# Laying out the decays of unit u+2 ahead of the wait for the state of unit u

### What does this kernel compute?

```python
mag = np.sqrt(a_re * a_re + a_im * a_im)
scale = np.minimum(mag, 0.999) / (mag + 1e-06)
a_re_n, a_im_n = (a_re * scale, a_im * scale)
for t in range(S):
    ar, ai = (a_re_n[:, :, t, :, None], a_im_n[:, :, t, :, None])
    new_re = ar * S_re - ai * S_im
    new_im = ar * S_im + ai * S_re
    kv = np.einsum('bhd,bhe->bhde', k[:, :, t], v[:, :, t])
    S_re, S_im = (new_re + kv, new_im)
    y[:, :, t] = np.einsum('bhd,bhde->bhe', q[:, :, t], S_re)
...
x = attn_out.transpose(0, 2, 1, 3).reshape(B * S, H * D)
x = _moe_ref(x=x, **moe_kwargs)
return _moe2_ref(x=x, **moe2_kwargs)
```

### What does the change do?

ScalarE's order within a unit is new. `guess_inverse(u+1)` and `place_decays(u+2)` stand at its head, then the two copies of k rows, `squares(u+2)` and `magnitude(p)`; the wait for state and y comes behind them. For a unit that opens a batch the layout, the squares and their sum stay where they were. The decays `a` of the next piece are squared at the end of a unit, one unit ahead, and VectorE adds those squares after its first scan step. TensorE sums the squares of u+2 behind y of u, in place of the `keep_warm` matmuls; these stay, two instead of four, where no sum stands and u+6 is still a unit.

```diff
@@ -149,6 +149,7 @@
 
     kept = lambda u: u - u // NCH
     passes_on = lambda u: u % NCH < NCH - 1
+    opens_batch = lambda u: u % NCH == 0
     span = lambda p: slice(p % NCH * STEPS, min(p % NCH * STEPS + STEPS, MID))
     hi_of = lambda u: mem.x[:, u, 0, :, :]
     lo_of = lambda u: mem.x[:, u, 1, :, :]
@@ -432,13 +433,13 @@
                 a, p = u + 1, u + NCH + 1
                 product(p, 0)
                 sums(p, 0)
+                if p + 1 < UNITS:
+                    add_squares_of_a(p + 1)
                 product(p, 1)
                 mask(u, 0)
                 sums(p, 1)
                 mask(u, 1)
                 product(p, 2)
-                if p + 1 < UNITS:
-                    add_squares_of_a(p + 1)
                 sums(p, 2)
                 product(p, 3)
                 sums(p, 3)
@@ -550,6 +551,7 @@
                 squares(u)
             guess_inverse(0)
             magnitude(NCH + 1)
+            square(NCH + 2)
 
             for u in range(UNITS):
                 p = u + NCH + 2
@@ -559,21 +561,24 @@
                         act.wait_ge(y_done, u)
                     nc.scalar.activation(krow[:, part, :, :], pairs(bank), ACT.Copy).then_inc(k_rows, 1)
 
+                if u + 1 < UNITS and not opens_batch(u + 1):
+                    guess_inverse(u + 1)
+                if u + 2 < UNITS and not opens_batch(u + 2):
+                    place_decays(u + 2)
                 if passes_on(u):
                     place_k_rows(RE, kt_re)
-                if u + 1 < UNITS:
+                    place_k_rows(IM, kt_im)
+                if u + 1 < UNITS and opens_batch(u + 1):
                     guess_inverse(u + 1)
-                if passes_on(u):
-                    place_k_rows(IM, kt_im)
                 if u >= 2:
                     place_logits(u - 2)
+                if u + 2 < UNITS and not opens_batch(u + 2):
+                    squares(u + 2)
                 if p < UNITS:
-                    square(p)
+                    magnitude(p)
                 if u:
                     act.wait_ge(x_back, u)
                     nc.scalar.activation(hi_of(u - 1), xt, ACT.Copy).then_inc(xhi_placed, 1)
-                if p < UNITS:
-                    magnitude(p)
                 if u + 2 >= UNITS:
                     n = u + 2 - UNITS
                     act.wait_ge(weights_in, 32)
@@ -590,9 +595,11 @@
                         own = slice(hh * ROW, (hh + 1) * ROW)
                         copied = nc.scalar.activation(wide[own, :, :, hh, :], state[own, 1 - u % 2, :, :, :], ACT.Copy)
                     copied.then_inc(wide_ready, 1)
-                if u + 2 < UNITS:
+                if u + 2 < UNITS and opens_batch(u + 2):
                     place_decays(u + 2)
                     squares(u + 2)
+                if p + 1 < UNITS:
+                    square(p + 1)
             act.wait_ge(x_back, UNITS)
             nc.scalar.activation(hi_of(UNITS - 1), xt, ACT.Copy).then_inc(xhi_placed, 1)
             place_logits(UNITS - 2)
@@ -666,7 +673,7 @@
                 for h in range(1, H, 2):
                     last = score(h)
                 last.then_inc(scored, 1)
-                if u + 1 < UNITS:
+                if u + 1 < UNITS and (u == 0 or opens_batch(u + 1)):
                     sum_squares(u + 1)
                 if passes_on(u):
                     turn_k(IM, kt_im)
@@ -700,8 +707,10 @@
                         last = nc.tensor.matmul(yb[:, h * D:(h + 1) * D], sc[:, h, :], vn[:, u % 3, h, :],
                                                 start=c == 0, stop=c == 0 or h % 2 == 1)
                 last.then_inc(y_done, 1)
-                if u + NCH < UNITS:
-                    for n in range(4):
+                if u + 2 < UNITS and not opens_batch(u + 2):
+                    sum_squares(u + 2)
+                elif u + NCH < UNITS:
+                    for n in range(2):
                         keep_warm(sc_a)
             turn_x(UNITS - 1)
             logits(UNITS - 2)
```

### Where does the old version spend its time?

The page is one execution under the profiler, slowest core; times in us unless marked ns, Lnnn a source line. Parts: engine busy times, 40 slices in busy tenths (PEclk is TensorE's granted clock), DMA queues, the critical chain, the costliest instruction groups (busy, mean ns, idle before and its releaser), DMA issues. The chain is left out here.

```text
span 2569.3 us, 41296 instructions
## 1 busy us (share of the span) xinstructions
PE 2368.6 (92%) x14170; PEld 2237.0 (87%) x14171; DVE 1161.4 (45%) x2533; ACT 747.6 (29%) x1293; POOL 188.1 (7%) x176
## 2 busy tenths in 40 slices
PE   0398888999999999999999999999999999599998
PEld 0266666789999999999999999999999999488897
DVE  6787888554443333333333333333333322665543
ACT  4465666441112112111112111112112122344322
POOL 0000000000101101101101001011011000022221
PEclk9888889889999999999999999999999999699999
DMA  3012121110000000000000000000000011434210
GB/s 125 24 44 88 31 87 42 46 37 25 25 0 25 25 0 24 24 0 24 3 21 24 0 24 24 0 24 24 0 24 25 0 44 38 143 117 133 80 38 21
DMA packets 44717, 96.81 MB, mean 38 GB/s; under 512 B 4101, under 2 KB 26651, under 8 KB 44640
## 3 DMA queue, kind: packets, MB, share of 16 engines
q1 hardware_dynamic: 40672, 84.97, 9.7%
q0 software_dynamic: 3968, 10.82, 1.3%
HBM read 161.83 MB, written 10.81 MB: 67 GB/s over the span
## 5 line engine op out<-in xcount | busy, mean ns | idle before, releaser
L991 PE MATMUL bank<-x_parts,w_hi 128*128 (+1 forms) x3072 | 783.7, 336 | 0.1
L876 ACT ACTIVATE h_hi<-bank 128x384 fp32r<-128x384 f32 x512 | 250.2, 492 | 1250.6 <-PE bank L991 1250.5
L991 PEld LDWEIGHTS bank<-x_parts,w_hi 128*128 128x128 f32 x3072 | 554.5, 188 | 0.2 <-DVEq L913 0.2
L945 DVE SCALAR_TENSOR_TENSOR h_lo<-bank,h_hi 128x384 fp32r<-128x384 f32 x512 | 284.1, 557 | 577.4 <-ACT h_hi L876 577.4
L991 PE MATMUL bank<-x_parts,w_lo 128*128 (+1 forms) x1536 | 514.0, 335 | 0.0
L1003 PE MATMUL bank<-w_hi,h_hi 128*128 128x384 f32 x1536 | 513.3, 334 | 0.0
L1003 PE MATMUL bank<-w_hi,h_lo 128*128 128x384 f32 x1536 | 513.1, 334 | 0.0
L1003 PE MATMUL bank<-w_lo,h_hi 128*128 128x384 f32 x1536 | 513.0, 334 | 0.0
L965 DVE SCALAR_TENSOR_TENSOR mixed<-bank,gate,mixed 128x384 f32 (+1 forms) x336 | 207.7, 618 | 442.5 <-PE bank L1003 442.5
L991 PEld LDWEIGHTS bank<-x_parts,w_lo 128*128 128x128 f32 x1536 | 289.1, 188 | 0.0
L1003 PEld LDWEIGHTS bank<-w_lo,h_hi 128*128 128x128 f32 x1536 | 288.3, 188 | 0.0
(11 more groups left out here) (199 smaller groups left out, 2071.3 us busy)
## 6 DMA issues: line engine op xcount, KB each, us to landing
routed_w_raw<-in_moe_w SPq DMA_DIRECT2D x64, 1536.0 KB, 6.8
w_raw<-in_moe_w SPq DMA_DIRECT2D x32, 768.0 KB, 6.0
q_k<-in_qk SPq DMA_DIRECT2D x24, 512.0 KB, 3.6
decay<-in_a SPq DMA_DIRECT2D x20, 528.0 KB, 5.0
v_rows<-in_v SPq DMA_DIRECT2D x24, 192.0 KB, 2.4
mixed_rows<-mixed SPq DMA_DIRECT2D x4, 1152.0 KB, 4.6
decay<-in_a SPq DMA_DIRECT2D x4, 432.0 KB, 4.2
routed_x<-mixed_rows,gather_now POOLq DMA_INDIRECT x31, 3.1
```

What stands on the lines that cost most here:

```text
L876: nc.scalar.activation(h_parts[par][0][:, c, :], h_bank[c], ACT.Relu).then_inc(h_hi, 1)
L945: nc.vector.scalar_tensor_tensor(out=h_parts[par][1][:, c, :], in0=h_bank[c], scalar=0.0, in1=h_parts[par][0][:, c, :].bitcast(F32), op0=A ...
L991: last = nc.tensor.matmul(h_bank[c].rearrange("p (u s) -> p u s", u=SUB), w1_parts[half][w][:, k, c * PT:(c + 1) * PT], mem.x[:, bass.ds(b ...
```

### What were the times without the change?

| | |
|---|---|
| median of 3 runs | 2570.36 us (2568.89 to 2571.2) |
| span of the profiled execution | 2569.3 us |
| PE, DVE, ACT busy over the span | 2368.6, 1161.4, 747.6 us |
| DVE busy in 250 to 300 us | 43.44 of 50 us |
| ACT busy in 250 to 300 us | 30.48 of 50 us |
| PE busy in 250 to 300 us, granted clock | 44.28 of 50 us, 0.86 |
| DVE busy in 500 to 550 us | 29.19 of 50 us |
| PE busy in 500 to 550 us, granted clock | 45.71 of 50 us, 0.97 |
| ACT copies y of two successive units at | 254.18 and 275.42 us |
| the same of two late units at | 502.64 and 517.28 us |

### What happened to the run time?

The kernel now needs 2.3% less time.

The changed kernel took 2511.74 us (four runs, 2509.34 to 2515.88) against 2570.78 us for the kernel before in the same series; the ratio is 0.9771 with a 95% interval of 0.9757 to 0.9785. That is 59.0 us less, where 46 was forecast.

A forecast was written before the change was run, and what follows sets the result against it. VectorE was taken to bound the scanning units, with TensorE busy 45.71 of 50 us in the late ones. 2570.4 us less 42 (scanning) and 4 (late) gave 2524 us, 2511 to 2543 in 8 of 10 cases.

The forecast's parts named there:

- the direction: Whole kernel: the change makes it faster, chance 0.94; within 0.2% 0.03, slower 0.03.
- the scanning term: Units where VectorE still scans: 49.4 us of wait for the square of `a` goes, some 7 us comes back, 42 us gained.
- the late term: Late units: VectorE's wait for the inverse goes but becomes waiting for scores; 0 to 1 us a unit, 4 us gained.
- The bound of the scanning units: Scanning units: VectorE, busy 43.44 of 50 us, sets their length; about 20.5 us should fall to about 17.5.
- some 7 us for new waits: Scanning units: taken off the gain for old sum and guess around batch openings, waits for the inverse and delayed k rows.
- the other side of the same loop: Scanning units: ScalarE's waits of 57.4 us for the state and 55.5 us for the sum are not added to the gain.
- The strongest way to the other side: Without fillers TensorE runs at low clock and sets 24 units of 21 us or more: about 2580 us; slower 0.03.

### Why the direction and the scanning term were right, and the late term too small

The change made the kernel 59.0 us faster (2570.8 to 2511.7 us), where 46 were forecast: 42 in the scanning units, in which VectorE still scans decays, and 4 in the late ones. The main cause is the removal of one wait. Before, VectorE stood still for 49.4 us in fifteen scanning units until ScalarE had squared `a`, because that square came behind a loop over the wait for the new state, the layout and squares of the decays, TensorE's sum and the guess of the inverse. With `a` squared one unit ahead and nothing else changed, that wait was 1.7 us, ordinary scanning units were 17.9 us long instead of some 20.6, y of unit 17 (the first without a scan) was copied at 426.8 us instead of 466.7, and the kernel took 2528.1 us, 42.7 less than before. With the layout and the sum moved and `a` squared in its old place it took 2525.0 us, because that opens the same loop and gives the late units their gain as well. The two gains overlap and can't be added.

- **The bound of the scanning units was named rightly.** The prediction said that VectorE, busy for 43.44 of 50 us, bounds them, and that a unit would come down to about 17.5 us. It came down to 17.9, with VectorE busy for 17.59 us of it.
- **The term of 42 us for the scanning units was right**: 40.0 us were measured. It was the wait of 49.4 us less some 7 us for new waits. New waits did come: after the change the inverse cost VectorE 4.6 us and the scores 5.6, where neither cost it anything in the same part of the kernel before (110 to 440 us).
- **That ScalarE's waits for the state and for the sum are the other side of the same loop, and are not to be added, was right.** The proof is that the halves of the change do not add there: squaring `a` ahead alone gave 39.9 us in the scanning units, moving layout and sum alone 26.9, both together 40.0. In ordinary units either half was enough (17.9 us each); only around the openings of batches, where layout and sum stay where they were, and ahead of the first unit was the square needed.
- **The term for the late units was mis-sized: 4 us forecast, 17.6 measured** (88.7 to 71.2 us from unit 17 to the last). The prediction argued that TensorE was busy for 45.71 of 50 us (500 to 550 us), so that VectorE would wait for scores in place of the inverse, and counted 0 to 1 us a unit. That exchange happened (scores 18.9 to 21.6 us of wait, inverse 20.4 to none). Two things were missed. First, the stretch that was read reaches over only the last four of the six intervals between late copies of y. These gained 6.1 us, 1.8 in each of the two units that ran at full clock before too: in one of them TensorE was busy for 13.00 of 14.60 us before, the rest being a wait for ScalarE's squares, and for 12.90 of 12.90 in a late unit after. Second, the two intervals ahead of that stretch gained 11.5 us, and little of that was work: TensorE took 35.3 us from the end of y of unit 17 to that of unit 19 before and 24.0 after, of which 3.6 were four fillers, 1.3 a wait for VectorE, and 6.3 the low clock (19.20 us at a granted clock of 0.65 of full speed for the matmuls that took 12.88 after at 1.00, and 12.94 at 1.00 in the old order with the gap ahead of them filled).
- **All of the late gain comes from the moved layout and sum.** With both moved and `a` squared in its old place the late part was 71.2 us, with `a` squared ahead alone 87.7. The sum also stands where the fillers stood: with four fillers kept behind it the late part was 75.9 us, so 4.8 of the 17.6 us went with their removal. The new order on ScalarE needs the new place of the sum: with the sum back behind the scores the kernel took 2585.2 us and the late part 92.3, both worse than before the change, since ScalarE then waits for the sum before it lays out the decays and copies k's rows, and TensorE waits for those rows in the same unit.
- **The strongest way to the other side did not come about, though its first half did.** The prediction feared that without the fillers TensorE would run at the lower clock and set a unit's length. Its granted clock fell, from 0.88 to 0.77 up to unit 17, but VectorE still bounded the units. With four fillers kept the clock was 0.91, ordinary scanning units were 17.9 us as without them, and the kernel took 2524.6 us, 12.9 more. The fear was right for another order: with the sum back in its old place a unit was 24.9 us long at a clock of 0.57, and 17.4 to 17.9 at 0.90 to 1.00.

The forecast of 2524 us was 12 us too high; its late term alone was 13.6 us short. The measured time lies 0.7 us inside the lower end of the stated range. One thing stays open. How much of the late gain is due to the clock in other executions was not settled: with one late gap filled the runs of the old order fell into two groups some 15 us apart.

### What carries over to other kernels?

When an engine waits for a cheap operation at the end of a long loop over other engines, take that one operation ahead first; here it alone gave 42.7 us, and all the rest of the change 16.4 more. Before a stage is called full because an engine is busy there, look at every unit of the stage and not at one stretch of it, and take out of the busy time the fillers and what a low clock adds; then look whose wait the remaining idle time is. Setting an operation at the head of an engine's order holds up all that stands behind it: here it paid only with its input made ready a unit earlier, and cost more than it brought without.

### What did the runs show of the hardware?

- The granted clock of TensorE differs from unit to unit within one kernel, and the same matmuls last 2.05 us (half of the scores) or 1.98 us (the sum) at a granted clock of 1.00, which is 2.4 GHz, and 3.78 us both at 0.50, which is 1.2 GHz (289.3 to 296.5 us of the run with only the sum in its old place). In the profiled run with the gap of 1.27 us behind y of unit 18 filled, the next unit ran at 1.00 instead of 0.68; five of that kernel's ten runs were some 15 us longer than the other five, the profiled one among them.
- The Trainium skill, "ScalarE: Activation LUTs", section "What ACT_TABLE_LOAD costs", gives about 1283 ns for a table load and about 1380 ns more for a drain. The trace agrees with the first (48 loads in the magnitudes of the pieces, mean 1283 ns) and not with the second, and the trace decides here: in the changed kernel a load starts at 281.24 us, 0.02 us behind the squares ahead of it, and the activation behind it at 282.54 us, 0.02 us behind the end of the load.
